# Idle TensorE products moved and added around the first maxima of an attention kernel, the first scores ahead of head 1's maxima, and the first weight remainder computed earlier

**Profile.** One profiled execution on the slowest core, in us unless ns is written; L12 is line 12 of the kernel. 1 busy time (PEld: TensorE's weight loads), 2 busy tenths in 40 slices (PEclk: granted clock), 3 DMA queues, 4 the chain that ended last, 5 costly groups with the idle time before them and its releaser, 6 DMA issues.

```text
span 799.2 us, 11694 instructions
## 1 busy us (share of the span) xinstructions
PE 784.5 (98%) x3789; PEld 607.8 (76%) x3789; DVE 515.1 (64%) x892; ACT 342.9 (43%) x593; POOL 205.2 (26%) x151
## 2 busy tenths in 40 slices
PE   6899999999999999999999999999999999999998
PEld 4666666666657888888888888888888888888886
DVE  6587777777576455577776454577776554666665
ACT  5566776777564232333334222243324222233322
POOL 4489999999952000000000100000000000000000
PEclk9899999999999999999999999999999999999999
DMA  4434534433314322132234323122224323123321
GB/s 150 110 95 115 127 93 119 139 81 101 105 56 133 115 82 91 54 105 86 99 105 172 118 79 105 52 101 85 105 98 164 120 79 118 52 80 106 105 79 66
DMA packets 38216, 80.84 MB, mean 101 GB/s; under 512 B 6376, under 2 KB 10472, under 8 KB 38176
## 3 DMA queue, kind: packets, MB, share of 16 engines
q1 hardware_dynamic: 37408, 79.27, 31.0%
q10 hardware_dynamic: 768, 1.08, 0.4%
HBM read 62.98 MB, written 3.15 MB: 83 GB/s over the span
## 4 chain that ended last, share of the span: by engine, by line
PE 95%; ACT 2%; DVE 2%; issue 1%; DMA 0%; ACTq 0%; SPq 0%; DVEq 0%
PE psum L1127 8%; PE psum L1133 8%; PE psum L1128 8%; PE psum L967 8%; PE psum L957 6%; PE psum L1145 5%; PE psum L1160 5%; PE psum L1161 5%; PE psum L1146 5%; PE psum L1151 5%; PE psum L1173 5%; PE psum L1099 4%; PE psum L1100 4%; PE psum L934 4%; PE psum L931 4%; PE psum L1113 4%
## 5 line engine op out<-in xcount | busy, mean ns | idle before, releaser
L659 DVE TENSOR_REDUCE m_half<-psum 128x1 f32<-128x384 f32 x192 | 104.5, 557 | 53.0 <-PE psum L957 52.4
L1127 PE MATMUL psum<-x_hi,q 128*128 128x512 f32 x288 | 112.3, 390 | 0.8 <-DVE k L735 0.8
L443 ACT ACTIVATE p_all<-psum 128x384 f32<-128x384 f32 x192 | 87.5, 485 | 58.4 <-PE psum L934 56.0
L1128 PE MATMUL psum<-x_hi,k 128*128 128x512 f32 x288 | 112.1, 389 | 0.0
L365 POOL TENSOR_TENSOR acc<-acc,p_all 128x768 f32<-128x768 f32 x60 | 109.9, 1831 | 7.4 <-ACT p_all L443 3.2
L850 DVE TENSOR_TENSOR acc<-p_all,psum 128x512 f32<-128x512 f32 x36 | 24.7, 687 | 128.0 <-ACT p_all L576 128.0
L505 ACT ACTIVATE q<-raw 128x512 fp32r<-128x512 f32 x84 | 53.1, 632 | 109.4 <-PE psum L1173 68.6
L576 ACT ACTIVATE p_all<-psum 128x512 f32<-128x512 f32 x36 | 21.6, 599 | 161.6 <-PE psum L1133 161.6
L874 DVE TENSOR_TENSOR acc<-p_all 128x512 f32<-128x512 f32 x48 | 33.2, 692 | 69.3 <-ACT p_all L601 69.3
L1133 PE MATMUL psum<-x_lo,q 128*128 128x512 f32 x288 | 77.0, 389 | 0.0
L735 DVE TENSOR_TENSOR k<-raw,q 128x512 fp32r<-128x512 f32 (+1 forms) x84 | 76.7, 913 | 0.3 <-ACT q L499 0.3
(11 more groups left out here) (140 smaller groups left out, 1474.7 us busy)
## 6 DMA issues: line engine op xcount, KB each, us to landing
raw<-w_dram SPq DMA_DIRECT2D x132, 256.0 KB, 2.9
raw<-w_dram SPq DMA_DIRECT2D x36, 512.0 KB, 3.5
raw<-qk_dram SPq DMA_DIRECT2D x8, 768.0 KB, 4.6
vv<-v_dram SPq DMA_DIRECT2D x8, 384.0 KB, 3.3
q<-lo SPq DMA_DIRECT2D x8, 384.0 KB
x_t<-x_h SPq DMA_DIRECT2D x32, 96.0 KB, 2.2
k<-lo SPq DMA_DIRECT2D x8, 378.0 KB
k<-k SPq DMA_DIRECT2D x7, 384.0 KB, 3.5
```

The source lines that it names most:

```text
L443: s.activation(p_of(h, kt)[:, HALF * e:HALF * e + HALF], psum[:, n % NS, 0:HALF], ACT.Exp, scale=SCALE).then_inc(exped, 1)
L659: d.tensor_reduce(m_half[:, w // 2, w % 2:w % 2 + 1], ps_max[w % NM], AX.X, ALU.max).then_inc(max_taken, 1)
L1127: t.matmul(bank, wi_hi[par][:, q], x_hi[:, c, :], start=(c == 0), stop=False)
L1128: t.matmul(bank, wi_lo[par][:, q], x_hi[:, c, :], start=False, stop=False)
```

**Starting point.**

| | before |
|---|---|
| time, median of 3 | 801.28 us (801.07 to 801.39) |
| profiled execution | 801.0 us, span 799.2 us |
| PE busy | 784.5 us (98%) |
| DVE busy | 515.1 us (64%) |
| ACT busy | 342.9 us (43%) |
| POOL busy | 205.2 us (26%) |
| chain that ended last | PE 95%, ACT 2%, DVE 2%, issue 1% |
| granted TensorE clock | 0.996 over the span |

**Reference program.**

```python
q_assign = np.argmax(np.einsum('bhsd,hcd->bhsc', q_n, c_n), axis=-1)
k_assign = np.argmax(np.einsum('bhsd,hcd->bhsc', k_n, c_n), axis=-1)
mask = q_assign[:, :, :, None] == k_assign[:, :, None, :]
scores = scale * np.matmul(q, k.transpose(0, 1, 3, 2))
scores = np.where(mask, scores, -1000000000.0)
scores = scores - np.max(scores, axis=-1, keepdims=True)
attn = np.exp(scores)
attn = attn / (np.sum(attn, axis=-1, keepdims=True) + 1e-09)
out = np.matmul(attn, v)
...
g = xn @ w_gate                       # first MLP, 512 -> 1536 -> 512, on RMS-normalised x
silu = g * (1.0 / (1.0 + np.exp(-g)))
y = (silu * (xn @ w_val)) @ w_out
...
r = np.maximum(y @ w_in, 0.0)         # second MLP, 512 -> 2048 -> 512
out = (s * (r * r) + b) @ w_out
```

**Modification.** Four things change. In `maxima`, for head 0, the two idle products stand ahead of the wait for the bank (`max_taken`) and no longer behind it. `turn_m` of head 0 has four idle products of 512 columns ahead of its wait, and four more behind its six products. In the very first slot of scores (head 0, slot 0) the first score comes ahead of the maxima of head 1, and the three maxima of that slot follow one after the first score and two after the second. In VectorE's program the remainder of the first weight block moves from behind the third addition of head 15 to behind the first one. Nothing is computed differently.

```diff
--- before.py
+++ after.py
@@ -797,6 +797,7 @@
                 rows = h % 2 == 0 and 1 <= GR < NPAIR
                 if h == BH - 1:
                     add_last(1)
+                    rest_of_wi(0, 0, 0, IN1)
                     add_last(2)
                 for w in range(2, U):
                     if live(h + 1):
@@ -824,7 +825,6 @@
                     take_max(h + 2, 0)
                     take_max(h + 2, 1)
             add_last(3)
-            rest_of_wi(0, 0, 0, IN1)
             add_last(4)
             add_last(5)
             rest_of_wi(0, 1, 1, IN1)
@@ -949,10 +949,10 @@
                         pe.wait_ge(placed1[p], placed1_by(G))
                         pe.wait_ge(rounded, N_RND * G + 5 + i)
                     wait(pe, m_copied, h)
-                wait(pe, max_taken, U * h + w + 1 - NM)
                 if h == 0 and w > 0:
                     keep_running(G_TOK)
                     keep_running(2 * P)
+                wait(pe, max_taken, U * h + w + 1 - NM)
                 j, f = divmod(w, 2)
                 t.matmul(ps_max[w % NM], q1[p][0:KM, i, P * j:P * j + P],
                          k1[p][0:KM, i, HALF * f:HALF * f + HALF], start=True, stop=True).then_inc(max_scored, 1)
@@ -984,6 +984,9 @@
                 last.then_inc(den_done, 1)
 
             def turn_m(h):
+                if h == 0:
+                    for n in range(4):
+                        keep_running(G_TOK)
                 pe.wait_ge(m_set, h + 1)
                 if h == 0:
                     pe.wait_ge(const_dve, N_CONST_DVE)
@@ -1051,18 +1057,22 @@
                         widen_rr(0, 7)
                     if live(h + 2):
                         maxima(h + 2, 0)
-                if top and kt != 2:
+
+                ahead = top and kt != 2 and (h, kt) != (0, 0)
+                if ahead:
                     maxima(h + 1, first)
                 if live(h):
                     scores(h, kt, 0)
                 if top:
-                    maxima(h + 1, first + (kt != 2))
+                    maxima(h + 1, first + ahead)
                 if kt == 5 and live(h + 2):
                     maxima(h + 2, 1)
                 if live(h):
                     scores(h, kt, 1)
                 if top and kt < 3:
-                    maxima(h + 1, first + (2 if kt < 2 else 1))
+                    maxima(h + 1, first + ahead + 1)
+                    if (h, kt) == (0, 0):
+                        maxima(h + 1, first + 2)
                 if kt == 4 and live(h + 1):
                     turn_m(h + 1)
                 if kt == 0 and live(h - 1):
```

**After the run.** Change in run time: -0.37%.

The changed kernel takes 798.17 us (median of 20 executions) against 801.35 us for the kernel before (20 executions): a ratio of 0.9963, 95% interval 0.9956 to 0.9971. The medians differ by 3.2 us; the interval of the ratio stands for 2.3 to 3.5 us. The forecast was 796.3 us with a range of 794.9 to 798.4.

A forecast was written before the change was run, and what follows sets the result against it. TensorE was taken to set the pace over the whole span, unless another engine then leads. Terms 1.7 + 0.5 + 2.2 + 0.8 = 5.2 us, less 0.2 us, gave 796.3 us, range 794.9 to 798.4.

The forecast's parts named there:

- Gapless maxima: Head 0's maxima: with idle products ahead of the wait, VectorE loses five gaps of 0.36 us, about 1.7 us.
- First score ahead of a waiting maximum: First score no longer stands behind a maximum of head 1 that waits 0.47 us for VectorE: 0.5 us.
- The clock: After head 0's turn: the granted clock should hold instead of falling to 0.50; about 2.2 us come back.
- possible 3.3: Stretch from about 28.3 to 34.9 us at clock 0.50: at full clock about 3.3 us shorter.
- ScalarE would take the lead: Same stretch: ScalarE, busy 4.98 of 6.5 us, leads once the clock holds, so only about 2.2 us return.
- If the clock still fell: Case of the clock still falling after the turn: some 2.2 us lost, time about 798.5 us; no chance given.
- The MLPs' first remainder: MLPs' start: TensorE's 0.78 us wait goes when the remainder is computed earlier, in a VectorE wait for exponentials: 0.8 us.
- late operands: Deduction of 0.2 us for the next pair's rows or GpSimd's additions arriving late.

**Why the prediction was right in direction and range, and too large.**

**Main cause.** The change took 3.2 us of 801.35 us (ratio 0.9963, interval 0.9956 to 0.9971) by three things: head 0's maxima run without gaps (its turn comes 1.55 us earlier), the clock stays at 2.4 GHz through head 0's scores (2.4 us by head 1's turn, where nothing else is changed), and TensorE's wait of 0.78 us at the MLPs' start is gone. It didn't take more because a chain of transfers lets only 2.73 us of the first two through. The chain ends in the key copy (`k<-k`), which copies the keys of heads 2 and 3 into the tile that the maxima read and is needed for the first maximum of head 2. That maximum comes 2.73 us earlier, made up of two pieces: the key copy is issued 1.49 us earlier (33.94 us for 35.43 us), and the 1.24 us by which TensorE used to come later than the copy landed (40.26 us against an estimated 39.02 us) are gone; now TensorE waits for it 0.92 us. The shift is still 2.58 us at head 14, and the earlier remainder of the first weights adds 0.85 us.

**Gapless maxima: right at its place.** I had expected 1.7 us from putting the idle products ahead of the wait for the bank. VectorE ran its 12 reductions in one piece of 6.56 us where they had taken 8.27 us, 1.7 us less; they began 0.17 us later in this trace, so head 0's turn came 1.55 us earlier. With these products alone put back behind the wait, the first maximum of head 2 came 1.34 us later and the kernel took 799.71 us, a ratio of 0.9976 in place of 0.9963, with another 1.40 us of waiting for a key copy at head 14.

**First score ahead of a waiting maximum: wrong.** I had counted as a gain the 0.47 us which a maximum of head 1 waited for VectorE ahead of the first score. With the gaps gone TensorE reached the first score before its last operand transfer had landed and waited 0.31 us for it at 25.62 us; and the maxima pushed behind the score lead, over a transpose in VectorE's program, to the chain that limits. In two kernels that differ up to head 1's turn only in this order, the new one started the first score 0.83 us earlier and had head 1's turn 0.11 us later: what the first score gains, the maxima behind it lose again. With the old order of this slot the changed kernel took 798.16 us, a ratio of 0.9969 (0.9954 to 0.9984): no difference that these runs resolve, and the first maximum of head 2 was 0.43 us earlier in its trace.

**The clock: it holds, and its size was right at its place; what limits it and what is left of it were wrong.** I had said that the idle products around the turn would let the clock hold and that 2.2 us of a possible 3.3 would come back, as ScalarE would take the lead. The kernel without these eight products showed a granted clock of 0.50 (1.2 GHz) from 25 us on, right after idle stretches of 0.85 and 1.09 us, and in every execution a mean of 0.993 to 0.996; with them, in the trace, it stayed at 1.00 (2.4 GHz). With the eight products alone added to the kernel before, the clock held in all 11 executions (mean 0.999 or more), and the stretch from the first score to head 1's turn took 7.57 us in place of 9.98: 2.4 us, close to the 2.2. In the changed kernel that stretch takes 8.25 us, only 1.73 us less than before, because of the new order of the first slot: with the old order put back it took 7.61 us. The possible 3.3 us were read a little low: windows with a clock of 0.69 from 28 to 29 us and 0.59 from 34 to 35.5 us put the half clock, as an estimate, from 28.4 to 35.2 us, not to 34.9. Of the Trainium skill, the page "TensorE: Matmul & The Clock Gate" says in its terms that the penalty is about the throttled time times the share of pulses withheld. An estimate by it from the windows before gives 3.4 us; the traces show 2.4 us with nothing else changed.

ScalarE did not take the lead in that stretch. It was busy 5.95 of 6.5 us from 28 to 35.5 us (one window left out), but TensorE itself 6.45, and the waits of TensorE's weight loads that ended on another engine between the first score and head 1's turn, 1.2 us in three pieces, all ended on VectorE's reductions.

What became of the gain was the other error: I had set aside 0.2 us for operands of the next pair that come late, and 0.99 us were lost there (3.72 us ahead at head 1's turn, 2.73 us at the first maximum of head 2). The eight products alone, added to the kernel before, show this cap by itself: head 1's turn 2.4 us earlier, first maximum of head 2 only 1.5 us earlier behind a wait of 0.88 us for the key copy, and 1.4 us at the end (ratio 0.9983, 0.9975 to 0.9992).

**If the clock still fell: the time forecast too low.** I had written that 2.2 us would then be lost and the time be about 798.5 us. Without the eight products the clock fell, about 4 us earlier than in the kernel before, and the ratio was 0.9979 (0.9971 to 0.9988), some 799.7 us. In the traces the first maximum of head 2 came 2.4 us later than in the changed kernel, and the end 2.7 us later. Of the 1.7 us by which that kernel's turn was ahead of the kernel before, 0.3 us were left at the first maximum of head 2. A quicker stretch of maxima without the fill is worth little, since the fall moves forward with it.

**A mixture the forecast did not have.** I gave one likeliest time for a clock that holds. In 13 of 20 executions it held (mean 0.998 or more, median 798.08 us), in 7 it did not (0.994 to 0.996, median 800.36 us). Where in those 7 it fell is not shown: no trace of one was taken. The kernel before is a mixture too: of 48 executions 26 have a mean clock of 0.995 or 0.996 and take 801.0 to 801.9 us, 22 have 0.993 or 0.994 and take 802.0 to 803.0 us; its trace is of the first kind. In the two kernels that kept the idle products behind the wait but had the eight at the turn, the clock held in all 17 executions; in the kernels with gapless maxima and the eight products it fell in 20 of 50 (changed kernel 7 of 20, key copy first 7 of 12, old order of the first slot 5 of 12, three more idle products 1 of 6). So the fragility goes with the gapless maxima. Its cause stays open. TensorE's wait of 0.31 us for the first score's operand is a poor candidate: with the old order of the first slot the trace shows no such wait, and 5 of 12 executions still lost the clock. Three more idle products in the idle stretches did not settle it (1 of 6). The median of all 20, 798.17 us, lies in the forecast's range, 0.2 us below its upper bound; their mean, 798.9 us, doesn't, so that the time was inside is partly luck.

**The MLPs' first remainder: right.** 0.8 us were expected from computing the first weights' remainder earlier; the wait of 0.78 us is gone and the shift grows from 2.58 to 3.43 us over the end of attention. It went into a stretch in which VectorE waited for exponentials. Each of the six kernels with the earlier remainder needs 29.7 us from head 14's joined maxima to the MLPs' first product, the two without it 30.6 us.

**The sum.** Forecast 1.7 for the maxima + 0.5 for the order + 2.2 for the clock + 0.8 for the remainder, less 0.2 for late operands, 5.0 us. The runs have 1.55 + 2.4 for the maxima and the clock by themselves, less 0.2 for the order and what the traces differ in otherwise, 3.7 us at head 1's turn; then - 0.99 at the key copy, - 0.15 until head 14 and + 0.85 at the MLPs, 3.4 us for the profiled pair. What failed is the term of 0.5 us for the order, which gave nothing, and the 0.2 us for late operands, which were 1.0 us; maxima, clock and remainder came within 0.2 us of their terms. So the gain was forecast too large by two terms, and the time came out near the upper edge of the range.

**What the cap is made of.** The key copy stands in the transfers' queue behind eight small row transfers, the cluster rows of the same two heads (issued in 5.3 us) and takes 3.5 us to land. The Trainium skill's page "DMA: Bandwidth & Descriptors", section "Anatomy of one DMA", splits a transfer into a fixed part of about 2.0 us and one that goes with the bytes; it is fitted there for another issuing path. An estimate by it gives 2.9 us for 384 KB, less than the 3.5 us here. Putting the copy ahead of the four transfers of the keys' rows made the first maximum of head 2 0.72 us earlier and lost 0.76 us at head 6, where the rows then stood behind a wait for rounding, and 0.76 us again at head 14: 799.22 us, ratio 0.9976 (0.9961 to 0.9991), no gain. The same wait shows elsewhere too: with the maxima's idle products behind the wait, TensorE waited 1.40 us for the key copy at the first maximum of head 14. So a gain in front of them is only kept up to the first that is late.

**What to carry to other kernels.**

When a stretch of the bounding engine is to become faster, follow every input of the next landmark, not only the engine that takes the lead: the slack of each (here 1.24 us for one copy) is the most that a faster engine can give there, and whatever starts that chain earlier adds to it. Work moved behind the first instruction of such a stretch is not gone: the first score came earlier, and head 1's turn did not. Idle matrix products that hold the clock belong ahead of a wait, where they fill time that is lost anyway; behind a wait each pair of maxima cost VectorE 0.36 us. And look at the granted clock of each timed execution beside its time: a median of a mixture tells neither of its parts.

**What was not expected of the hardware.**

Without the eight products at the turn, two idle stretches of TensorE of 0.85 and 1.09 us with six short products between them were followed by a granted clock of 0.50 until about 35 us, some 10 us, although TensorE was busy 3.73 of 4 us from 28 to 32 us and all of the next 4 us. The kernel before fell after the same kind of stretch but ran at 1.00 until about 28 us, 2 us after the end of its second idle stretch, where the other fell before that stretch had ended. And the same program can hold or lose the clock from one execution to the next: seven losses in 20, at a price of 2.3 us between the medians.
